# Decay attention ahead of two mixture layers: attention matmuls in plain fp32 on parts of TensorE's array

## The diff under test

The splits of q and k are gone, with their buffers, their semaphores and the zeroed halves. Scores and q on state are plain fp32 matmuls of 64 rows and 64 output partitions, on the four quarters of the array. Scores on v, the state update and the gate logits are matmuls of 128 rows and 64 output partitions, on its two column halves. The state is kept without its zero quarters. The heads are laid out by their place in the pair (all first ones, then all second ones) in v, k, the mask and PSUM, and the copy of the outputs puts them back in order. The outputs take two banks in place of one; the logits share the transposes' bank. The transposes go ahead of the next tile's scores.

```diff
@@ -108,13 +108,9 @@
         att_mem = ExitStack()
         qk_in = sb("qk_in", [P, UN, 2, PAIRS, P], at=att_mem)
         kv_in = sb("kv_in", [P, UN, 2, DM], at=att_mem)
-        q_h = sb("q_h", [P, 2, PAIRS, 2, P], F32R, at=att_mem)
-        q_l = sb("q_l", [P, 2, PAIRS, 2, P], F32R, at=att_mem)
         s_m = sb("s_m", [P, 2, H, P], at=att_mem)
-        state = sb("state", [P, B, PAIRS, P], at=att_mem)
+        state = sb("state", [P, B, PAIRS, D], at=att_mem)
         mask = sb("mask", [P, H, P], at=att_mem)
-        k_h = sb("k_h", [P, 2, PAIRS, P], F32R, at=att_mem)
-        k_l = sb("k_l", [P, 2, PAIRS, P], F32R, at=att_mem)
         q_dec = sb("q_dec", [P, 2, PAIRS, P], at=att_mem)
         k_dec = sb("k_dec", [P, 2, DM], at=att_mem)
         att_mem.close()
@@ -137,7 +133,7 @@
         powers = sb("powers", [REP, H, LEN], at=small_mem)
         lam_sb = sb("lam_sb", [REP, H], at=small_mem)
         lam_pair_sb = sb("lam_pair_sb", [P, PAIRS], at=small_mem)
-        old = sb("old", [P, PAIRS, P], at=small_mem)
+        old = sb("old", [P, PAIRS, D], at=small_mem)
         q_pow = sb("q_pow", [P, PAIRS, P], at=small_mem)
         w_gate_sb = sb("w_gate_sb", [P, KT, E], at=small_mem)
         logit = sb("logit", [P, NT, E], at=small_mem)
...
@@ -295,9 +285,10 @@
 
 
 
-        psO, psU, psX, psG = (bank[:, i, :] for i in (4, 5, 6, 7))
-        psS = [bank[:, b:b + 2, :].rearrange("p a t -> p (a t)") for b in (0, 2)]
-        psU4 = psU.rearrange("p (a t) -> p a t", a=PAIRS)
+        psS = [bank[:, b:b + 2, :] for b in (0, 2)]
+        psO, psX = bank[:, 4:6, 0:PAIRS * D], bank[:, 6, :]
+        psU, psG = bank[:, 7, 0:PAIRS * D], bank[:, 6, 0:E]
+        halves = [(0, slice(0, D)), (1, slice(D, P))]
 
         psPos = bank[:, 0, 0:NT * E].rearrange("p (t e) -> p t e", e=E)
 
@@ -467,8 +458,7 @@
 
             for t in range(UN, NT):
 
-                sp.wait_ge(ql_ready, t - UN + 1)
-                sp.wait_ge(kl_ready, t - UN + 1)
+                sp.wait_ge(s_done, t - UN + 1)
                 sp.wait_ge(qdec_ready, t - UN + 1)
                 load_qk(t)
                 store_x(t - UN)
...
@@ -558,7 +544,7 @@
             def old_state(t):
 
                 pool.wait_ge(state_ready, t)
-                lp = q_pow[:, :, P - 1:P].to_broadcast([P, PAIRS, P])
+                lp = q_pow[:, :, P - 1:P].to_broadcast([P, PAIRS, D])
                 pool.tensor_tensor(old[:], state[:, t % B], lp, ALU.mult).then_inc(old_ready, 1)
 
             pool.wait_ge(qpow_step, POW_STEPS)
@@ -666,22 +652,14 @@
         @block.scalar
         def _(act):
 
-            def q_k(t):
-
-                act.wait_ge(qk_loaded[t % UN], 16 * (t // UN + 1))
-
-                ge(act, s_done, t - 1)
-                act.copy(q_h[0:D, t % 2, :, 0, :], qk_in[0:D, t % UN, 0])
-                act.copy(q_h[D:P, t % 2, :, 1, :], qk_in[D:P, t % UN, 0]).then_inc(qh_ready, 1)
-                act.copy(k_h[:, t % 2], qk_in[:, t % UN, 1]).then_inc(kh_ready, 1)
-
             def x_out(t):
 
                 act.wait_ge(o_done, t + 1)
 
                 ge(act, x_stored[t % UN], 16 * (t // UN))
                 ge(act, xt_done, t - UN + 1)
-                act.copy(x_sb[:, t % UN], psO).then_inc(x_ready, 1)
+                act.copy(x_sb[:, t % UN].rearrange("p (q a d) -> p a q d", a=2, d=D),
+                         psO.rearrange("p a (q d) -> p a q d", d=D)).then_inc(x_ready, 1)
 
             def x_t(t):
 
@@ -690,11 +668,7 @@
                 ge(act, logits_done, t - 1)
                 act.copy(x_T[:, t % 2].rearrange("p k t -> p (k t)"), psX).then_inc(xT_ready, 1)
 
-            q_k(0)
-            q_k(1)
             for t in range(NT):
-                if t + 2 < NT:
-                    q_k(t + 2)
                 if t:
                     x_t(t - 1)
                 x_out(t)
@@ -837,54 +811,34 @@
                 dve.tensor_tensor(powers[:, :, P + n:P + 2 * n], powers[:, :, P:P + n],
                                   powers[:, :, P + n - 1:P + n].to_broadcast([REP, H, n]), ALU.mult).then_inc(pow_step, 1)
                 n *= 2
-            dve.memset(q_l[0:D, :, :, 1, :].bitcast(F32), 0.0)
-            dve.memset(q_l[D:P, :, :, 0, :].bitcast(F32), 0.0).then_inc(low_zeros_ready, 1)
-
-            def q_k_low(t):
-
-                dve.wait_ge(qh_ready, t + 1)
-                for a, half in ((0, slice(0, D)), (1, slice(D, P))):
-                    i = dve.tensor_tensor(q_l[half, t % 2, :, a, :], qk_in[half, t % UN, 0],
-                                          q_h[half, t % 2, :, a, :].bitcast(F32), ALU.subtract)
-                i.then_inc(ql_ready, 1)
-                dve.wait_ge(kh_ready, t + 1)
-                dve.tensor_tensor(k_l[:, t % 2], qk_in[:, t % UN, 1], k_h[:, t % 2].bitcast(F32),
-                                  ALU.subtract).then_inc(kl_ready, 1)
 
             def masked(t):
 
                 dve.wait_ge(s_done, t + 1)
 
                 ge(dve, o_done, t - 1)
-                dve.tensor_tensor(s_m[:, t % 2].rearrange("p h t -> p (h t)"), psS[t % 2],
+                dve.tensor_tensor(s_m[:, t % 2].rearrange("p h t -> p (h t)"), psS[t % 2].rearrange("p a t -> p (a t)"),
                                   mask[:].rearrange("p h t -> p (h t)"), ALU.mult).then_inc(sm_ready, 1)
 
             def state_step(t):
 
                 dve.wait_ge(update_done, t + 1)
+                new = state[:, t % B].rearrange("p a d -> p (a d)")
                 if t < B:
-                    dve.wait_ge(zeros_ready, 3)
-                    dve.tensor_copy(state[0:D, t % B, :, 0:D], psU4[0:D, :, 0:D])
-                    dve.tensor_copy(state[D:P, t % B, :, D:P], psU4[D:P, :, D:P]).then_inc(state_ready, 1)
+                    dve.tensor_copy(new, psU).then_inc(state_ready, 1)
                 else:
                     dve.wait_ge(old_ready, t - B + 1)
-                    dve.tensor_tensor(state[0:D, t % B, :, 0:D], old[0:D, :, 0:D], psU4[0:D, :, 0:D], ALU.add)
-                    dve.tensor_tensor(state[D:P, t % B, :, D:P], old[D:P, :, D:P], psU4[D:P, :, D:P],
-                                      ALU.add).then_inc(state_ready, 1)
+                    dve.tensor_tensor(new, old[:].rearrange("p a d -> p (a d)"), psU, ALU.add).then_inc(state_ready, 1)
 
             def logits(t):
                 dve.wait_ge(logits_done, t + 1)
-                dve.tensor_copy(logit[:, t, :], psG[:, 0:E]).then_inc(logit_ready, 1)
-
-            q_k_low(0)
-            q_k_low(1)
+                dve.tensor_copy(logit[:, t, :], psG).then_inc(logit_ready, 1)
+
             dve.wait_ge(mask_in, MASK_IN)
             masked(0)
             for t in range(NT):
                 if t + 1 < NT:
                     masked(t + 1)
-                if t + 2 < NT:
-                    q_k_low(t + 2)
                 if t:
                     logits(t - 1)
                 if t < NT - B:
@@ -1099,30 +1053,40 @@
 
             def scores(t):
 
-                pe.wait_ge(ql_ready, t + 1)
-                pe.wait_ge(kl_ready, t + 1)
+                pe.wait_ge(qk_loaded[t % UN], 16 * (t // UN + 1))
 
                 ge(pe, sm_ready, t - 1)
                 for p in range(PAIRS):
-                    i = three(pe, psS[t % 2][:, p * 2 * P:(p + 1) * 2 * P], k_h[:, t % 2, p, :],
-                              k_l[:, t % 2, p, :], q_h[:, t % 2, p].rearrange("p a t -> p (a t)"),
-                              q_l[:, t % 2, p].rearrange("p a t -> p (a t)"), p % 2 == 0, True)
+                    for a, rows64 in halves:
+                        for half, cols64 in halves:
+                            i = pe.matmul(psS[t % 2][cols64, a, p * P:(p + 1) * P], qk_in[rows64, t % UN, 1, p, cols64],
+                                          qk_in[rows64, t % UN, 0, p, :], start=p == 0, stop=True,
+                                          skip_group_check=True)
                 i.then_inc(s_done, 1)
 
+            def old_outputs(t):
+
+                ge(pe, x_ready, t)
+                pe.wait_ge(qdec_ready, t + 1)
+                pe.wait_ge(state_ready, t - B + 1)
+                for p in range(PAIRS):
+                    for a, rows64 in halves:
+                        for half, cols64 in halves:
+                            pe.matmul(psO[cols64, a, p * D:(p + 1) * D], q_dec[rows64, t % 2, p, cols64],
+                                      state[rows64, t % B, p, :], start=p == 0, stop=False, skip_group_check=True)
+
             def outputs(t):
 
-                ge(pe, x_ready, t)
-                if t >= B:
-                    pe.wait_ge(qdec_ready, t + 1)
-                    pe.wait_ge(state_ready, t - B + 1)
-                    for p in range(PAIRS):
-                        pe.matmul(psO[:, p * P:(p + 1) * P], q_dec[:, t % 2, p, :], state[:, t % B, p, :],
-                                  start=p == 0, stop=False, skip_group_check=True)
+                if t < B:
+                    ge(pe, x_ready, t)
```

(38 more changed lines are left out.)

## What the kernel has to compute

```python
# attention: q, k, v are [2, 8, 768, 64] in float32, lam is [8] (0.97 to 0.99)
for b in range(nb):                       # blocks of the sequence
    intra = np.einsum('bhic,bhjc->bhij', qb, kb) * Dmask[None]      # lam ** (i - j), 0 above the diagonal
    intra = np.einsum('bhij,bhjd->bhid', intra, vb)
    inter = np.einsum('bhid,bhde->bhie', qb * lam_pow[None], kv_state)
    out[:, :, sl] = intra + inter
    kv_state = lam_block[None, :, None, None] * kv_state + np.einsum('bhsd,bhse->bhde', kb * rev_pow[None], vb)
x = attn_out.transpose(0, 2, 1, 3).reshape(1536, 512)
# one expert of 8 per token, chosen by argmax(x @ w_gate)
h = np.maximum(xe @ w1[e], 0.0); out[mask] = gate_w[mask, None] * (h @ w2[e])
# second layer
h = x @ w_in; out = (h - np.tanh(h)) @ w_out
```

## Where the time went without the edit

| | before |
|---|---|
| median of 3 runs | 571.85 us (570.88 to 572.28) |
| profiled execution, time / span | 571.01 us / 569.3 us |
| TensorE matmul busy | 529.9 us (93%) |
| VectorE / ScalarE / GpSimd busy | 405.8 / 278.5 / 330.1 us |
| granted TensorE clock, mean | 0.98 |
| last matmul of the attention stage ends in the chain at | 91.6 us |
| first expert product in the chain | 109.8 us |
| DMA moved | 65.29 MB, mean 115 GB/s |

### One profiled run, no edit

The page is one execution under the profiler, slowest core; times in us unless marked ns, Lnnn a source line. Parts: engine busy times, 40 slices in busy tenths (PEclk is TensorE's granted clock), DMA queues, the critical chain, the costliest instruction groups (busy, mean ns, idle before and its releaser), DMA issues.

```text
span 569.3 us, 9899 instructions
## 1 busy us (share of the span) xinstructions
PE 529.9 (93%) x3430; PEld 476.4 (84%) x3431; DVE 405.8 (71%) x547; ACT 278.5 (49%) x503; POOL 330.1 (58%) x261
## 2 busy tenths in 40 slices
PE   2899994799999999999989999999999999999994
PEld 1799994698999999999987888888888888888883
DVE  8788865478545545536528999997997874997781
ACT  3444432276656655656636555455444443544431
POOL 7266630485545445444428999995865554775553
PEclk9999997699999999999999999999999999999998
DMA  7756650475775676675735000000100000010001
GB/s 212 285 197 226 213 185 37 114 223 184 216 245 188 220 231 183 222 241 190 224 111 206 2 1 1 2 0 1 55 20 1 2 0 1 37 38 1 1 0 74
DMA packets 33447, 65.29 MB, mean 115 GB/s; under 512 B 3680, under 2 KB 8800, under 8 KB 33376
## 3 DMA queue, kind: packets, MB, share of 16 engines
q1 hardware_dynamic: 31488, 58.49, 31.3%
q0 software_dynamic: 1920, 6.29, 3.2%
HBM read 58.22 MB, written 6.55 MB: 114 GB/s over the span
## 4 chain that ended last, share of the span: by engine, by line
PE 81%; DMA 7%; DVE 4%; issue 3%; ACT 2%; SPq 1%; POOL 1%; ACTq 0%; DVEq 0%; POOLq 0%
PE bank L317 24%; PE bank L319 23%; PE bank L318 23%; DMA wst<-in_w_dram 4%; PE bank L1124 3%; PE bank L1148 2%; PE bank L1133 2%; PE bank L1119 2%; DMA qk_in<-in_qk_t_dram 1%; ACT x_h L741 1%; PE bank L1200 1%; PE bank L1141 1%; POOL out_dram L637 1%; DMA x_sorted<-token_rows,tokid 1%; SPq L497 1%
## 5 line engine op out<-in xcount | busy, mean ns | idle before, releaser
L595 POOL TENSOR_TENSOR w_l<-wst,w_h 128x512 fp32r<-128x512 f32 x64 | 84.9, 1327 | 104.3 <-ACT w_h L712 104.3
L645 POOL TENSOR_SCALAR big<-h_sq 128x512 uint8<-128x512 f32 x48 | 80.3, 1674 | 38.2 <-ACT h_sq L796 37.9
L658 POOL TENSOR_TENSOR g_l<-g,g_h 128x512 fp32r<-128x512 f32 x48 | 63.8, 1329 | 45.8 <-ACT g_h L806 45.8
L317 PE MATMUL bank<-wo_h,g_h 128*128 128x512 f32 x192 | 75.4, 393 | 0.0
L319 PE MATMUL bank<-wo_l,g_h 128*128 128x512 f32 x192 | 75.2, 392 | 0.0
L318 PE MATMUL bank<-wo_h,g_l 128*128 128x512 f32 x192 | 74.7, 389 | 0.0
L319 PE MATMUL bank<-x_l,win_h 128*128 128x512 f32 x188 | 74.4, 396 | 0.0
L317 PE MATMUL bank<-xs_h,w_h 128*128 (+1 forms) x256 | 71.6, 280 | 2.6 <-DVE xs_l L1013 1.4
L317 PE MATMUL bank<-x_h,win_h 128*128 128x512 f32 x188 | 73.9, 393 | 0.0
L318 PE MATMUL bank<-x_h,win_l 128*128 128x512 f32 x188 | 73.7, 392 | 0.0
L317 PE MATMUL bank<-h_h,w_h 128*128 128x232 f32 x256 | 71.3, 278 | 1.2 <-DVE h_l L997 1.2
(11 more groups left out here) (164 smaller groups left out, 1250.1 us busy)
## 6 DMA issues: line engine op xcount, KB each, us to landing
wst<-in_w_dram SPq DMA_DIRECT2D x128, 256.0 KB, 2.9
qk_in<-in_qk_t_dram SPq DMA_DIRECT2D x12, 512.0 KB, 5.4
kv_in<-in_kv_dram SPq DMA_DIRECT2D x12, 512.0 KB, 3.8
win<-in_w_in_dram SPq DMA_DIRECT2D x8, 512.0 KB, 4.7
wo<-in_w_out_dram SPq DMA_DIRECT2D x8, 512.0 KB, 9.3
token_rows<-x_sb SPq DMA_DIRECT2D x12, 256.0 KB, 2.0
mask<-decay_powers SPq DMA_DIRECT2D x4, 128.0 KB, 3.0
decay_powers<-powers SPq DMA_DIRECT2D x1, 256.0 KB, 3.3
```

What stands on the lines that cost most here:

```text
L317: pe.matmul(dst, lh, rh, start=start, stop=False, skip_group_check=True)
L595: pool.tensor_tensor(w2_l[:, j % STG], wst2[:, j % STG], w2_h[:, j % 2].bitcast(F32), ALU.subtract).then_inc(w2l_ready, 1)
L645: pool.tensor_scalar(big[:, f % 2], h_sq[:, f % 2], T * T, None, ALU.is_ge).then_inc(big_ready, 1)
L658: pool.tensor_tensor(g_l[:, f % 2], g[:, f % 2], g_h[:, f % 2].bitcast(F32), ALU.subtract).then_inc(gl_ready, 1)
```

## Forecast, written ahead of the run

The prediction took the attention stage to be bound by TensorE at 6.34 us a tile. Eleven tiles at 4.6 save 19 us and the start about 2, so 572 less 21 is 551, put as 552 us, range 543 to 577.

## On the chip

Run time went down by 3.0%.

The changed kernel takes 554.9 us (median of 10 runs, 549.9 to 558.0) where the kernel before takes 571.6 us (median of 10, 569.3 to 573.3): 0.970 of the time, with a 95% interval of 0.967 to 0.973. The profiled execution took 554.15 us, with a span of 552.4 us.

What follows compares the result with a forecast made beforehand.

Steps and rivals of the forecast that it cites:

- The tiles: Attention stage, eleven tiles: each from 6.34 us to an estimated 4.6, together 19 us less.
- the start: Start of the kernel: the splits behind ScalarE's wait for the third q and k fall away, another 2 us or so.
- a small even cost: Attention tiles: issue of some 130 pairs, counted with three array-shape changes in going from 3.7 to 4.6 us per tile.
- What paces the full array: TensorE in attention: the load of a 128-column weight, not streamed columns, sets 0.106 to 0.111 us; 64 columns take about 0.054.
- The sum of a tile: One attention tile: the six stages take 3.7 us, and 4.6 with three changes of array shape and issue.
- The allowance: Each attention tile: 0.9 us for three changes of array shape and the issue of some 130 pairs.
- The way to the other side: Attention: weight loads queue for one path at 0.054 us, or issue costs as much; tile 7.8, kernel 588 us; slower 0.20.
- The other engines: Attention tiles: VectorE loses its splits, GpSimd needs 3.3 us per tile, transfers a share of about 0.75; all allow the pace.

## Review

### Why the prediction was right

The prediction was 552 us with a range of 543 to 577, faster with a chance of 0.75; measured were 554.9 us for 571.6. The sign and the mechanism held: parts of the array that work side by side. That the sum came within 3 us is in part luck. The tiles brought 2 us more than said and the start 3 us more, and waits for TensorE's own instructions with the lower clock behind them, which the sum had only as a small even cost, took 8 us back.

**The main cause.** Small matmuls on different quarters or column halves of TensorE's array run side by side when they are neighbours in the program. A tile of the attention takes 4.1 us where it is clean and mostly 4.4 us, for 6.34 before, and the attention was bound by TensorE without a gap, so its end moved from 91.6 to 73.8 us. With the same instructions ordered part after part a tile took 6.95 us and the kernel 576.3 us, 0.7% more than before the change. The Trainium skill says in "TensorEngine Tiling (Array Packing)", under Key Properties, that different tiles of the array can load weights and multiply in parallel. The trace agrees: 32 instructions of q on state in 0.46 us are 14 ns each, and in the block order, 0.98 us for the same 32, they are 31 ns each.

**What paces the full array.** The prediction read from the chain of waits that 8, 64 and 128 columns cost the same 0.11 us per instruction, took the load of a 128-column weight for the limit, and put half of it, 0.054 us, for a 64-column weight. (Its reading passes over the state update, whose eight instructions took 0.99 us, 0.124 each.) The gate logits, which stream 8 columns, went from 0.85 to 0.42 us and the state update from 0.99 to 0.51, and with the logits back on the full array 0.85 came back exactly. With the parts one after the other the price of one part alone can be read: on one half, instructions with a 64-column weight start 0.06 us apart, for 64 streamed columns as for 8, and scores on one quarter, which stream 128 columns, 0.11 us apart. So halving the weight halves the price, as forecast, until the streamed columns are more than the weight's; the gain beyond that, a stage in half the time with twice the instructions, is the overlap.

**The sum of a tile.** Foretold were 0.86 for scores, 0.6 for q on state, 0.87 for scores on v, 0.45 for logits, 0.5 for the state and 0.44 for transposes, 3.7 in all, and 4.6 with shape changes and issue. Measured were 1.03, 0.46, 1.08, 0.42, 0.51 and 0.59. The prices were right to a few ns: in the trace a quarter starts its next score instruction every 0.109 us, and a half its next one on v every 0.058. Scores, scores on v and the transposes are each about 0.15 us longer than their instructions at these prices (8 x 0.109, 16 x 0.058, and 0.44 before the change). These are the three stages that begin with a change of the array's shape, so the three changes cost some 0.45 us together, and an even cost of issue, the other part of the 0.9 us allowed, does not show in a clean tile. The allowance was too large by 0.5 where a tile is clean and 0.2 elsewhere. Eleven tiles at 1.92 us would have been 21 us for the 19 of the prediction.

**The start.** TensorE's first matmul on v began 3.1 us earlier (14.51 for 17.59), and its wait of 2.1 us for the low part of q at 22.5 us fell away, since the splits are gone. Together that is 5 us, more than the 2 allowed.

**What the sum lacked.** With those two terms as they came, 21 and 5 us, the kernel would have gained 26 us; it gained 17. The prediction counted the issue of many instructions as an even cost. It came as whole gaps instead: 1.73, 1.40 and 2.05 us amid matmuls that wait for no semaphore, 5.2 us together. Behind the first and third the granted clock fell from 1.00 to 0.50 (1.2 GHz; 30 to 32 us) and to 0.67 (62 to 65 us, 2.4 GHz for part of them and 1.2 for the rest), and the two tiles behind them lost about 3 us more, by their stages at either clock (scores 1.92 for 1.03, for one). A further 0.9 us was lost after the attention (17.8 us at its end, 16.9 at the kernel's). Together that is 9 of the 9 us. The 0.3 us by which most tiles exceed the clean 4.1 are already in the 1.92; they are the same gaps, at their shortest.

**What the gaps are.** TensorE runs out of instructions. Its instructions are brought by transfers of 16 KB on a queue of their own, 12 of them in the first 75 us of the changed kernel for 5 in the first 95 us before. From 24 to 60 us there are eight, and eight places where TensorE's run is cut, each 251 or 252 matmuls and weight loads after the last. At each place TensorE goes on 1.3 to 1.6 us after a transfer has ended, be the gap long or short. Four of the eight, from the trace's records of packets and matmuls:

| transfer, start to end, us | TensorE goes on at | after the transfer's end | gap |
|---|---|---|---|
| 25.13 to 26.14 | 27.64 | 1.50 | 1.73 |
| 34.36 to 35.76 | 37.23 | 1.47 | a cut run |
| 47.69 to 49.64 | 51.22 | 1.58 | 1.40 |
| 59.31 to 60.27 | 61.73 | 1.46 | 2.05 |

In the five profiles of kernels whose parts alternate, 14 gaps of over 0.5 us stand amid such matmuls, and all 14 end 1.2 to 1.7 us after a transfer of instructions. So the gaps are late fetches, shown by their times; no run changed the fetches themselves. What makes a fetch late is shown in part. At the eighth place the gap was 2.05 us, 2.06 in a second profile of the same kernel and 1.51 with q, k and v cut to an eighth, each time under the loads of the expert weights, and it was gone when those were held back; the fetch then began 1.8 us after the cut before it, and 3.3 to 4.0 us after it in the other three. At the first seven places no single length can be compared, since the same kernel had 1.40 us at one of them and 0.03 the next time. Their sums can, on one profile each: 3.4, 4.3 and 5.4 us with full loads of q, k and v, and 1.1 us with an eighth of them. That heavy transfers lengthen the gaps is shown for the last place and likely for the others; why one fetch begins later or takes longer than another stays open.

**The way to the other side**, 588 us if weight loads of all parts queued for one path at 0.054 us each, did not come. At 14 ns per instruction of q on state there is no such path. It was a fair rival in size, though: losing the overlap by the order of the loops alone cost 21 us.

**The other engines** allowed the pace, as said. In the steady tiles TensorE waits for none of them. The transfers were put at a share of 0.75 and came to 0.86 from 40 to 49 us. The prediction asked only whether they could keep up, and not what they would do to TensorE's instructions.

### What to carry to other kernels

Where TensorE runs many small fp32 matmuls without a gap and each costs the same for 8 as for 128 columns, cutting them to halves or quarters of the array pays, even at twice or four times the instructions, but only if neighbours in program order use different parts. With the loop over the parts innermost they do. TensorE's instructions per microsecond have then to be counted beside the transfers: at 264 in 4.1 us, with transfers at shares of 0.8 to 1.0, this kernel lost 5 us to gaps and 3 us to the lower clock behind them, while with two stages back on the full array, at 216 in 5.5 us, it lost half a microsecond. By an estimate from the traces the clean tile of 4.1 us doesn't last: it uses up 251 instructions in 3.9 us, and even with q, k and v at an eighth TensorE went on after its cuts only every 4.2 us (at 31.39, 35.58 and 39.75 us), which makes a tile 4.4 us. A transfer of 16 KB on the instruction queue that ends shortly before TensorE goes on is the sign to look for.

### What was not expected of the hardware

- Each late fetch costs about 0.3 us even where the chain of waits shows almost no idle time. In the cut state update the next matmul started 0.27 us after the last one (36.97 to 37.23 us), where pairs otherwise follow at 0.06. Behind the cut the pace is the old one: pairs at 37.34, 37.40, 37.46 and 37.51 us.
- Not every long gap is followed by the lower clock: in one profile it stayed at 1.00 from 28 to 44 us, with a gap of 2.91 us in that time; in another it was 0.67 for 3 us after a gap of 2.05 us, and 0.50 from 30 to 32 us after one of 1.73.
- Matmuls of different parts overlap at the border of two blocks even when each block is of one part: the last scores of a quarter started 0.11 us apart with the first matmuls of the next stage between them. So in that order 32 scores cost 2.47 us and not 3.4.
- The changed kernel scatters more than the one before: 549.9 to 558.0 us over ten runs for 569.3 to 573.3, and the time goes with the mean granted clock (549.9 us at 0.980, 558.0 us at 0.959). Gaps of unlike length from run to run, 2.91 us in one profile where another has none, fit this, but no run ties the two.
- A change of the array's shape costs some 0.15 to 0.2 us here. Gate logits on the full array right behind another full-array stage took their old 0.85 us; scores on v on the full array behind a stage on quarters took 1.93 us for 1.73, and the transposes, behind a stage on halves, 0.59 for 0.44.
